# Gate matmuls between row tiles, wide sums of squares, and weight ranges from sums of squares

## The diff under test

- The gate matmuls of the eight experts stand one expert at a time after row tiles 36, 38, ..., 50, with two weight buffers in place of four.
- The squares of q and k are added with one wide addition for each chunk into an accumulator of five blocks, which TensorE sums at the end; a batch's first chunk is squared straight into it.
- The range of a weight quarter is no longer the largest magnitude, found by VectorE, but the largest sum of squares of a partition, which ScalarE accumulates as it squares. This holds for both expert layers.
- No weight piece stands in the second batch's softmax; from tile 33 on there are one and two pieces in turn. The placement of a group of tiles comes two tiles later, and three PSUM banks serve the row tiles in place of four.
- In the second layer's preparation the ranges of expert e+1 alternate with the splits of expert e, one of each to an item, and VectorE computes the scales where the last range stood, no longer two pieces later.
- At the second stage's start, one VectorE subtraction comes ahead of the second item's scaling.

```diff
-    due = {1: 0, 2: 1, 8: 2, 14: 3, 24: 4, 33: 5, 43: 6, 57: 7}
+    due = {1: 0, 2: 1, 8: 2, 14: 3, 24: 4, 35: 5, 39: 6, 53: 7}
+    gates = {36 + 2 * n: n for n in range(EX)}
...
-    def tile(j):
+    def tile(j, quiet=False):
...
+        if j % G == 3 and j > G or j == NT:
+            order.append(("place", (j - 4) // G, 0))
+        if j == 33:
+            order.extend(("gload", n, 0) for n in range(2))
+        if j in gates:
+            order.append(("gate", gates[j], 0))
+            if gates[j] + 2 < EX:
+                order.append(("gload", gates[j] + 2, 0))
+        if j == 53:
             order.append(("gtop", 0, 0))
-        if j == 51:
+        if j == 56:
             order.append(("gscale", 0, 0))
-        if j in (37, 43):
-            order.extend(("gate", (0 if j == 37 else 4) + n, 0) for n in range(4))
         if j in due:
             order.append(("w", due[j], 0))
             prep.ready.add(due[j])
-        if j >= 4:
+        for _ in range(0 if j < 4 or quiet else 1 if j < 33 else 1 + j % 2):
             order.extend(prep.step())
...
-        tile(j)
+        tile(j, quiet=True)
...
     steps = list(tops[0])
     for e_ in range(EX):
-        steps += (tops[e_ + 1] if e_ + 1 < EX else []) + lows[e_]
+        for n in range(4):
+            steps += (tops[e_ + 1][n:n + 1] if e_ + 1 < EX else []) + lows[e_][n:n + 1]
...
-    norm_acc = r.take(BATCH * 2 * C)
-    norm_part = r.take(2 * C)
+    norm_acc = [r.take(J * C) for _ in range(2)]
...
+    squares = r.take(HW // 2, BF16)
+    sq_buf = [arena[:, VT0 - WE + i * J * C:VT0 - WE + (i + 1) * J * C] for i in range(2)]
...
+    def squared(e, moe, e_, n, raw, out):
+
+        done = 4 * (moe * EX + e_) + n
+        if moe == 0 and n == 0:
+            e.wait_ge(t_w[e_], 16)
+        if done:
+            e.wait_ge(s_top, done)
+        e.activation(out, raw, ACT.Square, scale=2.0 ** W_SQ,
+                     accum_out=weight_cols(moe, e_)[0][:, n:n + 1]).then_inc(s_top, 1)
+
     def scalar_program(e):
         for kind, n, s in order:
             if kind == "chunk":
                 b, j0, nj, rows = CHUNKS[n]
                 e.wait_ge(t_qk[n % RING], 32 * (n // RING + 1))
+                if n % PER_B == 0:
+                    if b:
+                        e.wait_ge(s_colsum, b)
+                    for acc, x in zip(norm_acc, chunk_views(n)):
+                        e.activation(acc, x, ACT.Square).then_inc(s_square, 1)
+                    continue
                 for i, x in enumerate(chunk_views(n)):
...
                     e.activation(sq_buf[i][0:rows, 0:nj * C], x, ACT.Square).then_inc(s_square, 1)
+            elif kind == "top":
+                squared(e, 0, n, s, raw1[n][:, s % 2 * (HW // 2) + s // 2 * HW:][:, 0:HW // 2], squares)
...
-                xb = x_bank[j % 4]
+                xb = x_bank[j % 3]
...
-                if kind == "low":
+                if kind == "top":
+                    e.wait_ge(t_raw2[s_ % RAW], 16 * (s_ // RAW + 1))
+                    squared(e, 1, e_, n, raw2[s_ % RAW], raw2[s_ % RAW])
+                else:
                     j, q = low_n(s_), QUARTERS[n][0]
                     e.wait_ge(s_scale[1], e_ + 1)
                     e.wait_ge(t_raw2[s_ % RAW], 16 * (s_ // RAW + 1))
...
-            if kind == "top":
-                if n == 0:
-                    e.wait_ge(t_w[e_], 16)
-                m = e.tensor_reduce(out=tops[:, n:n + 1], in_=raw1[e_][:, i * HW + a:i * HW + b], axis=AX.X, op=ALU.max,
-                                    apply_absolute_value=True)
-                if n == 3:
-                    m.then_inc(s_top[0], 1)
-            elif kind == "scales":
+            if kind == "scales":
                 e.wait_ge(s_allmax[moe], e_ + 1)
                 e.tensor_reduce(out=mx, in_=tops.rearrange("p (i n) -> p i n", n=2), axis=AX.X,
                                 op=ALU.max).then_inc(s_dve, own.up())
                 e.wait_ge(s_dve, own.n)
-                e.tensor_scalar_max(mx, mx, TINY).then_inc(s_dve, own.up())
+                e.tensor_scalar(ex, mx.bitcast(I32), 24, 23, ALU.logical_shift_right, ALU.logical_shift_left).then_inc(
+                    s_dve, own.up())
                 e.wait_ge(s_dve, own.n)
-                e.tensor_scalar(ex, mx.bitcast(I32), EXPO, None, ALU.bitwise_and).then_inc(s_dve, own.up())
-                e.wait_ge(s_dve, own.n)
-                e.tensor_scalar(sc, ex, -1.0, float((254 + W_TOP) << 23), ALU.mult, ALU.add).then_inc(s_scale[moe], 1)
+                e.tensor_scalar(sc, ex, -1.0, float(W_UP << 23), ALU.mult, ALU.add).then_inc(s_scale[moe], 1)
                 e.scalar_tensor_tensor(out=winv[:, moe * EX + e_:moe * EX + e_ + 1], in0=ex[:, 0:1].bitcast(F32),
-                                       scalar=2.0 ** (-2 * W_TOP), in1=ex[:, 1:2].bitcast(F32), op0=ALU.mult,
+                                       scalar=2.0 ** (2 * W_DOWN), in1=ex[:, 1:2].bitcast(F32), op0=ALU.mult,
                                        op1=ALU.mult).then_inc(s_dve, own.up())
             else:
...
-            if kind == "top":
-                e.wait_ge(t_raw2[s_ % RAW], 16 * (s_ // RAW + 1))
-                e.tensor_reduce(out=tops[:, n:n + 1], in_=raw2[s_ % RAW], axis=AX.X, op=ALU.max,
-                                apply_absolute_value=True).then_inc(s_prep, 1)
-            else:
+            if kind == "low":
                 j = low_n(s_)
                 e.wait_ge(s_high[1], j + 1)
                 e.scalar_tensor_tensor(out=split2(j, 1, q), in0=raw2_part(s_, q), scalar=sc[:, q:q + 1].bitcast(F32),
-                                       in1=split2(j, 0, q), op0=ALU.mult, op1=ALU.subtract).then_inc(s_prep, 1)
-            if s_ >= 2 and prep[s_ - 2][0] == "top" and prep[s_ - 2][2] == 3:
-                weights(1, "scales", prep[s_ - 2][1], 0)
+                                       in1=split2(j, 0, q), op0=ALU.mult, op1=ALU.subtract).then_inc(s_low[1], 1)
+            elif n == 3:
+                weights(1, "scales", e_, 0)
...
-                for i in range(2):
+                for i in range(2) if n % PER_B else ():
                     if i and n < POOL_SUMS:
                         continue
-                    acc = norm_acc[0:rows, (2 * b + i) * C:(2 * b + i + 1) * C]
-                    s_free = s_ksum_v if i else s_qsum
+                    acc = norm_acc[i][0:rows, 0:nj * C]
+                    before = sums(n - 1) - KP if i else sums(n - 1)
                     e.wait_ge(s_square, 2 * n + i + 1)
                     if i and n == POOL_SUMS:
-                        e.wait_ge(s_ksum_p, POOL_SUMS)
-                    if nj > 1:
-                        e.wait_ge(s_dve, own.n)
-                        e.tensor_reduce(out=norm_part[:, i * C:(i + 1) * C],
-                                        in_=sq_buf[i][:, 0:nj * C].rearrange("p (j c) -> p c j", j=nj), axis=AX.X,
-                                        op=ALU.add).then_inc(s_free, 1)
-                        e.wait_ge(s_free, n - POOL_SUMS + 1 if i else n + 1)
-                        e.tensor_tensor(out=acc, in0=acc, in1=norm_part[:, i * C:(i + 1) * C],
-                                        op=ALU.add).then_inc(s_dve, own.up())
-                    else:
-                        e.wait_ge(s_dve, own.n)
-                        e.tensor_tensor(out=acc, in0=acc, in1=sq_buf[i][0:rows, 0:C], op=ALU.add).then_inc(s_free, 1)
+                        e.wait_ge(s_ksum_p, KP)
+                    if before:
+                        e.wait_ge(s_ksum_v if i else s_qsum, before)
+                    e.tensor_tensor(out=acc, in0=acc, in1=sq_buf[i][0:rows, 0:nj * C], op=ALU.add).then_inc(
+                        s_ksum_v if i else s_qsum, 1)
...
-                b, j0, nj, rows = CHUNKS[n]
-                acc = norm_acc[0:rows, (2 * b + 1) * C:(2 * b + 2) * C]
-                e.wait_ge(s_square, 2 * n + 2)
-                m = nj
-                while m > 1:
-                    h = m // 2
-                    e.tensor_tensor(out=sq_buf[1][:, 0:h * C], in0=sq_buf[1][:, 0:h * C],
-                                    in1=sq_buf[1][:, (m - h) * C:m * C], op=ALU.add).then_inc(s_pool, own.up())
-                    e.wait_ge(s_pool, own.n)
-                    m -= h
-                if n:
-                    e.wait_ge(s_ksum_p, n)
-                e.tensor_tensor(out=acc, in0=acc, in1=sq_buf[1][0:rows, 0:C], op=ALU.add).then_inc(s_ksum_p, 1)
+                if n % PER_B:
+                    nj, rows = CHUNKS[n][2:4]
+                    acc = norm_acc[1][0:rows, 0:nj * C]
+                    e.wait_ge(s_square, 2 * n + 2)
+                    if sums(n - 1):
+                        e.wait_ge(s_ksum_p, sums(n - 1))
+                    e.tensor_tensor(out=acc, in0=acc, in1=sq_buf[1][0:rows, 0:nj * C], op=ALU.add).then_inc(s_ksum_p, 1)
...
-                    e.wait_ge(s_prep, s_ + 1)
+                    e.wait_ge(s_top, 4 * (EX + e_ + 1))
```

(96 more changed lines are left out.)

5 lines of the change are left out of this document (2 added, 3 removed).

## The computation

```python
qn = q / (np.linalg.norm(q, axis=1, keepdims=True) + 1e-06)   # q, k, v: (2, 5056, 256)
kn = k / (np.linalg.norm(k, axis=1, keepdims=True) + 1e-06)
s = kn.transpose(0, 2, 1) @ qn / tau
a = softmax(s)                                                # 256 x 256 for each batch
x = (v @ a).reshape(10112, 256)
# layer 1: e = argmax(x @ w_gate); out = prob_e * sigmoid(x @ w_output_gate)_e * (relu(x @ w1[e]) @ w2[e])
# layer 2: logits = x @ w_gate; pairs (row, expert) are taken in falling order of logit,
#          at most N // 8 rows for each expert; out = relu(x @ w1[e]) @ w2[e]
```

## Baseline

| | |
|---|---|
| time, median of 3 (lowest to highest) | 1479.89 us (1477.08 to 1481.27) |
| the profiled execution, its span | 1483.88 us, 1482.2 us |
| TensorE, matmuls busy | 1265.5 us (85%) |
| VectorE busy | 974.9 us (66%) |
| ScalarE busy | 521.6 us (35%) |
| GpSimd busy | 386.0 us (26%) |
| mean granted TensorE clock | 0.907 |

### One profiled run, no edit

One profiled execution on the slowest core, in us unless ns is written; L12 is line 12 of the kernel. 1 busy time (PEld: TensorE's weight loads), 2 busy tenths in 40 slices (PEclk: granted clock), 3 DMA queues, 4 the chain that ended last, 5 costly groups with the idle time before them and its releaser, 6 DMA issues.

```text
span 1482.2 us, 29239 instructions
## 1 busy us (share of the span) xinstructions
PE 1265.5 (85%) x10275; PEld 1017.0 (69%) x10275; DVE 974.9 (66%) x2672; ACT 521.6 (35%) x1146; POOL 386.0 (26%) x418
## 2 busy tenths in 40 slices
PE   7795897439899999999999724879999999999997
PEld 6683795338687888888888613556667585767676
DVE  5689536867666667766655577867787868773222
ACT  4545214413344444444443301313233323323443
POOL 5414324631111111111111102122232231423331
PEclk9997658869999999999999955979999999998999
DMA  8694735242445544654511002112031212132110
GB/s 291 226 389 174 297 119 207 102 132 88 156 158 185 184 160 161 198 194 150 178 34 48 24 6 87 72 30 95 27 107 34 96 44 86 51 98 87 42 48 25
DMA packets 59705, 181.19 MB, mean 122 GB/s; under 512 B 8656, under 2 KB 22864, under 8 KB 56496
## 3 DMA queue, kind: packets, MB, share of 16 engines
q1 hardware_dynamic: 41328, 136.72, 26.7%
q0 software_dynamic: 11472, 31.24, 6.5%
q10 hardware_dynamic: 6768, 11.36, 2.1%
HBM read 128.38 MB, written 50.91 MB: 121 GB/s over the span
## 4 chain that ended last, share of the span: by engine, by line
PE 48%; DVE 17%; issue 8%; ACT 3%; POOL 2%; DMA 1%; ACTq 0%; POOLq 0%; SPq 0%; DVEq 0%
PE bank L942 12%; PE bank L860 11%; PE bank L881 10%; PE bank L924 8%; PE bank L956 3%; DVE W L1768 2%; DVE arena L1566 2%; DVE arena L1743 2%; PE bank L966 1%; DVE arena L1524 1%; DVE arena L1245 1%; PE bank L847 1%; PE bank L909 1%; ACT arena L1132 1%; POOL arena L1952 1%
## 5 line engine op out<-in xcount | busy, mean ns | idle before, releaser
L860 PE MATMUL bank<-arena,W 128*128 128x256 f16 (+1 forms) x2256 | 248.8, 270 | 29.3 <-DVE arena L1492 29.3
L860 PEld LDWEIGHTS bank<-arena,W 128*128 x2256 | 211.0, 100 | 63.7 <-issue 34.4
L881 PE MATMUL bank<-W,arena 128*128 x2064 | 239.7, 276 | 0.0
L942 PE MATMUL bank<-W 128*128 128x256 f16 (+1 forms) x1920 | 236.1, 281 | 2.5 <-DVE W L1768 2.5
L924 PE MATMUL bank<-W 128*128 128x512 f16 (+1 forms) x1152 | 223.6, 347 | 1.7 <-DVE W L1768 1.2
L881 PEld LDWEIGHTS bank<-W,arena 128*128 128x128 f16 x2064 | 201.3, 98 | 29.9
L942 PEld LDWEIGHTS bank<-W 128*128 128x128 f16 (+1 forms) x1920 | 189.3, 104 | 26.0 <-DVE W L1768 2.7
L1768 DVE SCALAR_TENSOR_TENSOR W<-bank,W 128x512 f16<-128x512 f32 (+1 forms) x192 | 110.7, 592 | 115.4 <-ACT W L1168 115.0
L1524 DVE SCALAR_TENSOR_TENSOR arena<-bank,arena 128x512 f16<-128x512 f32 (+1 forms) x188 | 116.2, 640 | 101.6 <-ACT arena L1103 101.5
L1976 POOL DMA_INDIRECT out<-arena,W x80 | 84.1, 1051 | 324.5 <-ACT arena L1177 309.8
L924 PEld LDWEIGHTS bank<-W 128*128 128x128 f16 x1152 | 108.5, 99 | 81.8 <-issue 6.6
(11 more groups left out here) (280 smaller groups left out, 1611.4 us busy)
## 6 DMA issues: line engine op xcount, KB each, us to landing
arena<-w SPq DMA_DIRECT2D x64, 512.0 KB, 4.4
w_halves<-arena SPq DMA_DIRECT2D x32, 512.0 KB, 5.2
W<-w_halves SPq DMA_DIRECT2D x8, 2048.0 KB, 9.0
W<-w SPq DMA_DIRECT2D x6, 2048.0 KB, 11.9
arena<-rows_by_expert SPq DMA_DIRECT2D x39, 258.0 KB, 4.1
rows_mixed<-arena ACTq DMA_DIRECT2D x39, 258.0 KB, 4.1
arena<-vT SPq DMA_DIRECT2D x9, 1024.0 KB, 6.3
W<-q SPq DMA_DIRECT2D x14, 640.0 KB, 4.4
```

The source lines that it names most:

```text
L860: m = e.matmul(bank[c // 2][:, (c % 2) * 2 * P:(c % 2) * 2 * P + n], expert_w(i, wl * KC * FF + k_ * FF + c * P, P), x16[:, (xl * KC + k_) ...
L881: m = e.matmul(y_bank(i, t)[:, 0:CE], h[:, a:a + P], expert_w(i, W2H + (2 * c + wl) * CE, CE), start=(c == 0 and wl == 0 and hl == 0), sto ...
L942: m = e.matmul(yb[0:rows, 0:C], h2[:, a:a + rows], wb[:, 2 * HW + (2 * c + wl) * C:2 * HW + (2 * c + wl + 1) * C], start=(c == 0 and hl == ...
```

## Measured

Slower: a run takes 3.0% more time than it did.

The changed kernel takes 1522.81 us (median of 4 runs, 1516.32 to 1528.70), against 1478.50 us of the kernel before in the same comparison: a ratio of 1.0296, 95% interval 1.025 to 1.0342, so about 44 us slower. The profiled execution took 1521.72 us with a span of 1520.0 us.

A forecast was written before the change was run, and what follows sets the result against it. The prediction took VectorE's queue and the gate bursts to pace the first stage, and VectorE's wait for GpSimd's reduction to cost the second. 1480 - 35 + 48 = 1493 us, range 1462 to 1520 us.

The forecast's parts named there:

- 48 us lost in the second stage: Second stage: VectorE waits mid-item for GpSimd's reduction, rows ready about 6 us late for each of eight experts, some 48 us.
- 35 us won in the first: First stage: VectorE's returned waits and gates overlapping with other work should end it about 35 us earlier.
- VectorE's waits would come back, 20 us in all: First stage: about 15 us from TensorE's waits before a placement and in the second softmax, some 5 us from smaller ones.
- The gates, laid between tiles, would overlap with splits and scatters, 10 to 20 us: First stage: two gate bursts holding TensorE 50.5 us, laid between tiles, overlap with splits and scatters, giving 10 to 20 us.
- The strongest way to the other side: Full-clock gates make the first stage give back 50 us, VectorE's wait costs 3 us an expert: near 1454 us; faster 0.27.

## Review

### Why the prediction was right in its direction and wrong in its size

The forecast was 1493 us, slower, with a range up to 1520; the kernel took 1522.81 us, against 1478.50 us before. The sum had two terms, 48 us lost in the second stage and 35 us won in the first. The loss was right in its mechanism; the gain did not come.

**The main cause of the slowdown is that VectorE now waits for GpSimd's reduction over the partitions in the middle of an item.** The forecast said so: the scales of an expert were taken a whole item after the last range, and now right behind it, ahead of subtractions that TensorE needs. In the trace after, VectorE stands 43.2 us in all for the reduction, once for each of eight experts, where it never waited before. With the scales moved to the item's end and all else of the change kept, the kernel took 1492.32 us, 30 us less than the changed one; with the early scales alone put into the kernel before, it took 1510.11 us, 29 us more than that one. The second stage as a whole grew by 42.7 us where 48 were forecast: 27.4 us more of TensorE's pauses, and 14.6 us of a lower granted clock behind them, which the forecast had named and not priced.

That 48 and 42.7 lie so close is in part luck. The 48 us were eight pauses of about 6 us. The pauses behind the reduction were 4.27 to 5.30 us, 36.6 us in all; those behind GpSimd's second delay, the one before its next subtraction, fell from 21.6 to 16.4 us; and the clock made up most of the difference.

The reduction is short (0.39 us); the wait is for what comes ahead of it, 6.1 to 8.2 us in which GpSimd shows no instruction but a change of its configuration (16 of them for the 8 reductions in either trace). It is not ScalarE's squares that come late: for the reduction at 686.16 us the last one was done at 678.90 us. The Trainium skill, "GPSIMD Engine Reference", section 2.1 Instruction dispatch, says that the first call to freshly loaded code on GpSimd pays about 6 us with no visible instruction; these traces agree in kind, with 5.8 to 9.4 us in this stage, before the reduction and again before the next subtraction. That the delay here is such a load is not shown.

**The rest of the loss is settled only in part.** With the wait gone, about 11 us stayed, and they need both other parts of the second layer's change: with the squares on ScalarE and the old order the kernel took 1479.87 us, with the alternating order and no squares 1479.42 us, both level with the 1480.71 us of the kernel before. The rest lies in TensorE's pauses and the clock behind them: with both parts the pauses sum to 31.4 us and the stretched matmuls to 14.5 us, with one part alone to 26.4 and 24.7 us, and to 6.8 and 8.1 us. GpSimd's second delay averaged 8.2 us with both and 7.2 to 7.3 us with one. Why both are needed stays open.

**"The first stage should end about 35 us earlier" is the step that failed.** It ended 1.2 us earlier: the last scatter begins at 305.56 us, before at 306.79 us, and the first stage's change alone took 1477.72 us with a ratio of 0.999 (0.9965 to 1.0015). Where the 35 us went can be added up on TensorE, from 44 to 290 us, in us:

| | before | after |
|---|---|---|
| pauses for VectorE | 34.2 | 15.4 |
| pauses for ScalarE's copies | 10.6 | 19.8 |
| other pauses | 8.0 | 4.9 |
| gate matmuls | 50.5 | 43.4 |
| column sums of squares | 3.3 | 9.5 |
| the row tiles' 320 matmuls | 97.2 | 106.3 |

The rows sum to 4.5 us less, and TensorE's last matmul of the stage came 3.9 us earlier. The parts of the failed step:

- *VectorE's waits would come back, 20 us in all.* They did, 18.8 us of them (though the wide additions took about 1.7 us each, where 1.4 had been estimated), but the next engine in the queue took half of that: TensorE waited 9.2 us more for ScalarE, which got the squares. (Three PSUM banks in place of four also leave TensorE less room ahead of those copies; no run separates the two.) The first softmax's pause even rose from 2.15 to 7.85 us; ScalarE's squares of the new batch's first chunk now run there, 2.43 us between the column sums and their root. The forecast took the old waits off the sum without asking what waits next in the same list.
- *TensorE's other work had no term.* It grew. The column sums over five blocks took 6.2 us more, and the row tiles' matmuls 9.1 us more, 498 ns each in place of 466; from 220 to 275 us the granted clock was 0.69 in place of 0.83. The forecast put both at nothing.
- *The gates, laid between tiles, would overlap with splits and scatters, 10 to 20 us.* They took 43.4 us in place of 50.5. From 165 to 220 us TensorE was busy for all 55.00 us at a granted clock of 0.62 and held the tiles; and since the weight pieces are handed out by tile, VectorE did 17.66 us of work in the stretch, before 18.78. With half of the gate matmuls left out the stage's last scatter began 15.3 us earlier, so it is their time on TensorE that counts.
- *GpSimd had no term either.* Of TensorE's 3.9 us only 1.2 reached the end of the stage: its last 23 scatters, 0.30 us apart from 273.66 us on, end it.

The strongest way to the other side was gates at full clock between tiles and a wait of only 3 us for each expert. The first came in part: four of the eight gates ran at a granted clock of 0.86 to 0.96, the other four at 0.50. The second did not: the pause behind a reduction was 4.27 us at the least.

### What to carry to other kernels

A result that another engine delivers late belongs where the waiting engine has nothing urgent behind it: moving four tiny instructions from the middle of an item to its end, in the same order of everything else, was worth 30 us here. A gain from work taken off an engine is to be counted only after the same stretch has been read again for the engine that waits next and for the work that moved; here VectorE's waits fell by 18.8 us, all pauses by 12.7 us, and TensorE's own work grew by 8.2 us. And matmuls that fill TensorE are not hidden by spreading them out: between tiles they still took 43.4 us.

### What the runs showed of the hardware beyond what was expected

- GpSimd's scatters and reductions mostly stand next to each other without the long delay. In the first stage of the changed kernel a scatter that began at 118.63 us took 0.97 us and the next reduction began at 119.64 us; in that of the kernel before a reduction at 252.43 us took 0.37 us and a scatter followed 1.08 us behind it, when its slots were there. Only the first scatter behind the stage's first reduction came late with no other engine to wait for, by 8.04 us before and 6.34 us after. In the second stage the long delays stood between a reduction and a subtraction, 16 times.
- The delay is not a constant. Before the subtraction it averaged 7.35 us in the kernel before and 8.07 us in the changed one; before the reduction 7.7 us (the seven that the trace puts down to no other engine) and 6.7 us.
- Behind a pause of 4.55 us TensorE's next 48 matmuls took 7.08 us in place of 5.40 us, at a granted clock of 0.76, and behind one of 2.27 us 5.41 us, at 1.00. Part of what a pause costs is paid in the work that follows it. Its length alone does not decide: in the kernel before 6.92 us followed a pause of 2.42 us, and 5.41 us one of 2.59 us.
- A gate's 32 small matmuls, with TensorE busy throughout, took 6.83 us at a granted clock of 0.50 and 3.72 us at 0.96.
